# Gate logits of seven batches on VectorE instead of TensorE

## What was changed

In rounds b = 1 to 7 the fills "yt" and "lg" of the batch before are gone. Each of the 32 logits columns of that batch (four tiles, eight experts) is made by one VectorE instruction, a tile of y times a row of the gate's weights, summed over 512 elements; three follow at the end of every step from f = 0 until all are made. Each waits for the one before. The eight rows of gate weights, laid out on the host in the order of y's columns and given as one more input, are broadcast to 128 partitions by DMA, two at a time in a ring. y has four tiles in SBUF in place of two, and ScalarE's copy of a tile waits for the last logit of the same tile of the batch before. The last batch and the state rows keep the path over TensorE (TURNS_LAST). The scratch for GpSimd's DMA descriptors is 4096 in place of 8192, and the first turning of gathered rows stands at step 11 of the ninth round, not 10.

```diff
-        TURNS = {(0, 0): ("yt", 0), (0, 1): ("lg", 0), (0, 2): ("yt", 1), (1, 2): ("lg", 1),
-                 (1, 3): ("yt", 2), (2, 2): ("lg", 2), (2, 3): ("yt", 3), (3, 2): ("lg", 3)}
...
-            else:
-                t |= {k: (*v, b - 1) for k, v in (TURNS_LAST if b == B else TURNS).items()}
+            if b == B:
+                t |= {k: (*v, b - 1) for k, v in TURNS_LAST.items()}
...
+        def y_tile(tt):
+
+            return y_sb[:, tt, :] if tt < 2 else y_more[:, tt - 2, :]
+
+        LOGITS = [(0, 0), (0, 1), (1, 0), (1, 1), (0, 2), (0, 3), (1, 2), (1, 3),
+                  *((e, t) for e in range(2, E) for t in range(TS))]
+        PER_STEP = 3
+
+        def logits_of(b, f):
+
+            return LOGITS[PER_STEP * f:PER_STEP * f + PER_STEP] if 0 < b < B else []
...
+            def load_gate(b, e):
+
+                if b > 1 or e >= 2:
+                    eng.wait_ge(s["logit_made"], logits_until(b - (e < 2), (e - 2) % E, TS - 1))
+                eng.dma_start(gate_ring[:, e % 2, :], gate_v[e].to_broadcast([P, DM])).then_inc(gate_in[e % 2], 16)
...
+                    if b == 0 and f in (8, 9):
+                        load_gate(1, f - 8)
+                    for e in range(E):
+                        if 0 < b < B and gate_step(e) + 1 == f and (e + 2 < E or b + 1 < B):
+                            load_gate(b + (e + 2) // E, (e + 2) % E)
...
             def evac_y(b, tt):
-                n = b * TS + tt
                 eng.wait_ge(s["y_mm"], b * FC + FC)
-                if tt >= 2 or b:
-                    eng.wait_ge(s["yt_ready"], n - 1)
-                    eng.wait_ge(y_stored[tt % 2], b * 32 + (16 if tt >= 2 else 0))
-                eng.activation(y_sb[:, tt % 2, :].rearrange("p (m k c) -> p k m c", k=KC, c=32),
+                if b:
+                    eng.wait_ge(y_stored[tt], b * 16)
+                if b == B:
+                    eng.wait_ge(s["yt_ready"], tt + 1)
+                elif b:
+                    eng.wait_ge(s["logit_made"], logits_until(b, E - 1, tt))
+                eng.activation(y_tile(tt).rearrange("p (m k c) -> p k m c", k=KC, c=32),
...
+            def logit(b, e, t):
+
+                tile = (b - 1) * TS + t
+                eng.wait_ge(s["y_evac"], tile + 1)
+                eng.wait_ge(gate_in[e % 2], 16 * ((b - 1) * (E // 2) + e // 2 + 1))
+                if logits_until(b, e, t) > 1:
+                    eng.wait_ge(s["logit_made"], logits_until(b, e, t) - 1)
+                eng.tensor_tensor_reduce(spill[:, :], y_tile(t), gate_ring[:, e % 2, :], 1.0, 0.0, ALU.mult, ALU.add,
+                                         accum_out=logits[:, tile, e:e + 1]).then_inc(s["logit_made"], 1)
...
+                        for e, t in logits_of(b, f):
+                            logit(b, e, t)
...
-                if f == 10:
+                if f == FC - 1:
                     turn_rows(0, 0)
...
-    nc = _bacc.Bacc("TRN2", target_bir_lowering=False, num_devices=1, dynamic_dma_scratch_size=8192)
+    nc = _bacc.Bacc("TRN2", target_bir_lowering=False, num_devices=1, dynamic_dma_scratch_size=4096)
```

More of the change, by code:

```diff
@@ L13, with attention_gated_experts @@
 P = 128
-def attention_gated_experts(nc, x, state, w_a, w_b, w_out, w_gate, w1, w2, out):
+def attention_gated_experts(nc, x, state, w_a, w_b, w_out, w_gate, w1, w2, gate_rows, out):
     B, H, S, D = x.shape
@@ L60, in attention_gated_experts @@
     wg_v = w_gate.rearrange("(k m c) e -> k c m e", k=KC, c=32)
+    gate_v = gate_rows.rearrange("e (o d) -> e o d", o=1)
     w1_v = w1.rearrange("e (k p) (h c) -> e k h p c", p=P, c=512)
@@ L84, in attention_gated_experts @@
         logits = sb("logits", [P, T, E], F32)
+        y_more = sb("y_more", [P, 2, DM], F32)
+        spill = sb("spill", [P, DM], F32)
+        layers = ExitStack()
+        gate_ring = sb("gate_ring", [P, 2, DM], F32, layers)
+        layers.close()
         x_turned = sb("x_turned", [P, KC, P], F32)
@@ L226, in attention_gated_experts @@
         s = {n: sem(n) for n in (
-            "ident_ready", "zero_ready", "wg_in", "state_in", "w_hi", "w_lo",
+            "ident_ready", "zero_ready", "wg_in", "logit_made", "state_in", "w_hi", "w_lo",
             "fill_done", "fold0_done", "st_ready", "xt_ready", "s1_ready", "s1_max", "s1_sub", "s1_exp", "s1_sum",
@@ L247, in attention_gated_experts @@
         piece_out = [sem(f"piece_out{i}") for i in range(DEEP)]
-        y_stored = [sem(f"y_stored{i}") for i in range(2)]
+        y_stored = [sem(f"y_stored{i}") for i in range(TS)]
+        gate_in = [sem(f"gate_in{i}") for i in range(2)]
         w1_in, w2_in = ([sem(f"{n}_in{i}") for i in range(FLIGHT)] for n in ("w1", "w2"))
-        TURNS = {(0, 0): ("yt", 0), (0, 1): ("lg", 0), (0, 2): ("yt", 1), (1, 2): ("lg", 1),
-                 (1, 3): ("yt", 2), (2, 2): ("lg", 2), (2, 3): ("yt", 3), (3, 2): ("lg", 3)}
         HEADS = {(2, 4): ("xt", 0), (3, 3): ("xt", 1), (4, 0): ("s1", 0), (4, 2): ("s2", 0), (5, 2): ("a2t", 0),
@@ L327, in emptied @@
                     "a2t": ("a2t_ready", b * 2 + a + 1), "sr": ("sread_ready", b * 2 + a + 1),
-                    "yt": ("yt_ready", b * TS + a + 1), "lg": ("lg_ready", b * TS + a + 1),
+                    "yt": ("yt_ready", a + 1), "lg": ("lg_ready", a + 1),
                     "fold": ("sw_lo", lows_until(a))}[kind]
@@ L430, in attention_gated_experts, with logits_until, gate_step @@
         rows_turned = xt[:, 1, :]
+        def y_tile(tt):
[5 more added lines that the diff above has]
+            return LOGITS[PER_STEP * f:PER_STEP * f + PER_STEP] if 0 < b < B else []
+        def logits_until(b, e, t):
+            return (b - 1) * TS * E + LOGITS.index((e, t)) + 1
+        def gate_step(e):
+            return LOGITS.index((e, TS - 1)) // PER_STEP
         def statistics(small):
@@ L436, in store_y @@
             eng.wait_ge(s["y_evac"], b * TS + tt + 1)
-            src = y_sb[:, tt % 2, :]
+            src = y_tile(tt)
             if b == B:
                 for i in range(P // N):
-                    eng.dma_start(y_s[(P // N) * tt + i], src[N * i:N * i + N, :]).then_inc(y_stored[tt % 2], 16)
+                    eng.dma_start(y_s[(P // N) * tt + i], src[N * i:N * i + N, :]).then_inc(y_stored[tt], 16)
             else:
-                eng.dma_start(y_x[b, tt], src).then_inc(y_stored[tt % 2], 16)
+                eng.dma_start(y_x[b, tt], src).then_inc(y_stored[tt], 16)
         def first_matrix(k):
@@ L668, in _ @@
             eng.wait_ge(spans, 16)
-            for i in range(2):
-                eng.wait_ge(y_stored[i], 16 * (B * TS // 2))
+            for i in range(TS):
+                eng.wait_ge(y_stored[i], 16 * B)
             for i in range(DEEP):
@@ L717, in _ @@
             for i in range(2):
-                eng.wait_ge(y_stored[i], 16 * (B * TS // 2) + 16 * (P // N))
+                eng.wait_ge(y_stored[i], 16 * B + 16 * (P // N))
             eng.wait_ge(s["list_ready"], 1)
@@ L1325, in route_early @@
                     eng.wait_ge(s["iota_ready"], 6 + P // N)
-                    eng.wait_ge(s["lg_ready"], T1)
+                    eng.wait_ge(s["lg_ready"], TS)
+                    eng.wait_ge(s["logit_made"], (B - 1) * TS * E)
                     shift(0, T1)
@@ L1415, in _ @@
                 eng.tensor_copy(logits[:, T1 + tt, :], FB[:, tt, 0:E]).then_inc(s["lg_ready"], 1)
-            eng.wait_ge(s["lg_ready"], T)
+            eng.wait_ge(s["lg_ready"], TS + TN)
             shift(T1, T)
@@ L1579, in fill @@
                     for k in range(KC):
-                        last = eng.transpose(bank[:, k * P:k * P + P], y_sb[:, a % 2, k * P:k * P + P], ident[:, :])
+                        last = eng.transpose(bank[:, k * P:k * P + P], y_tile(a)[:, k * P:k * P + P], ident[:, :])
                 if kind == "lg":
-                    eng.wait_ge(s["yt_ready"], b * TS + a + 1)
-                    if a == 0 and b == 0:
+                    eng.wait_ge(s["yt_ready"], a + 1)
+                    if a == 0:
                         eng.wait_ge(s["wg_in"], 16 * KC)
@@ L1804, in _ @@
                 if tt == 0:
-                    eng.wait_ge(s["yt_ready"], T1 + 1)
+                    eng.wait_ge(s["yt_ready"], TS + 1)
                 else:
@@ L1871 @@
         args.append(nc.dram_tensor(f"in_{name}", a.shape, mybir.dt.from_np(a.dtype), kind="ExternalInput").ap())
+    wg = _np.asarray(inputs["moe2_w_gate"])
+    rows = _np.ascontiguousarray(wg.reshape(4, 4, 32, wg.shape[1]).transpose(3, 1, 0, 2).reshape(wg.shape[1], wg.shape[0]))
+    arrays["gate_rows"] = rows
+    args.append(nc.dram_tensor("gate_rows", rows.shape, mybir.dt.from_np(rows.dtype), kind="ExternalInput").ap())
     b, h, s, d = inputs["x"].shape
```

## The program it belongs to

```python
x = attention(x, state)                  # (4608, 512)
y = (x @ w_a) * (x @ w_b) @ w_out        # d_ff 1536
logits = y @ w_gate                      # (4608, 8)
expert_idx = argmax(logits, axis=1)
out[mask_e] = gate_w * (relu(y[mask_e] @ w1[e]) @ w2[e])
```

## Baseline

| | |
|---|---|
| median of three runs | 1292.12 us (1291.82 to 1293.66) |
| the profiled execution, its time | 1291.92 us |
| its span | 1290.2 us |
| TensorE busy | 1271.0 us, 99% |
| VectorE busy | 886.2 us, 69% |
| ScalarE busy | 479.8 us, 37% |
| GpSimd busy | 522.4 us, 40% |
| granted TensorE clock, mean | 0.995 |
| share of the chain of waits on TensorE | 91% |

### Profiler output for the unedited kernel

How to read it: one execution, slowest core, us unless ns; L and a number is a source line. 1 busy time by engine, 2 the same in 40 slices (tenths; PEclk the granted TensorE clock), 3 DMA queues, 4 the chain that set the end, 5 groups by cost and what they waited for, 6 DMA issues and landing times.

```text
span 1290.2 us, 20386 instructions
## 1 busy us (share of the span) xinstructions
PE 1271.0 (99%) x6268; PEld 1047.0 (81%) x6269; DVE 886.2 (69%) x1727; ACT 479.8 (37%) x842; POOL 522.4 (40%) x531
## 2 busy tenths in 40 slices
PE   8999999999999999999999999899999999999998
PEld 5778888888888888878888899678888888888886
DVE  5564476665676664675655656458888888888884
ACT  6663365553464543554524431212222222221222
POOL 0321253443354432444423320445555545555551
PEclk9999999999999999999999999899999999999999
DMA  7232365555456445545436727761496984151120
GB/s 225 65 101 80 115 181 173 160 174 166 126 172 196 147 148 163 164 147 182 152 135 229 262 99 263 257 217 54 145 362 243 336 313 168 49 176 43 49 43 1
DMA packets 130868, 209.09 MB, mean 162 GB/s; under 512 B 49384, under 2 KB 51432, under 8 KB 130792
## 3 DMA queue, kind: packets, MB, share of 16 engines
q1 hardware_dynamic: 84032, 147.76, 33.4%
q10 hardware_dynamic: 38112, 40.51, 10.6%
q0 software_dynamic: 8656, 19.94, 5.0%
HBM read 156.25 MB, written 54.26 MB: 163 GB/s over the span
## 4 chain that ended last, share of the span: by engine, by line
PE 91%; DVE 4%; POOL 1%; issue 1%; ACT 1%; DMA 1%; SPq 0%; ACTq 0%; POOLq 0%; DVEq 0%
PE YB L1710 20%; PE OB L1678 17%; PE HH L1664 16%; PE BB L1643 11%; PE AB L1643 11%; PE FB L1600 4%; PE FB L1571 2%; PE FB L1586 2%; PE FB L1511 2%; PE FB L1580 1%; PE FB L1547 1%; PE FB L1596 1%; DVE SW L1031 1%; POOL xg L692 1%; PE FB L1557 1%
## 5 line engine op out<-in xcount | busy, mean ns | idle before, releaser
L1390 DVE STREAM_TRANSPOSE h_sb<-HH 32x256 f32<-32x256 f32 x576 | 257.0, 446 | 32.8 <-PE HH L1664 24.9
L625 POOL TENSOR_TENSOR raw<-raw,upper 128x512 f32<-128x512 f32 x128 | 167.0, 1305 | 246.7 <-DVE upper L1049 246.7
L1664 PE MATMUL HH<-WS,xgh 128*128 x656 | 206.3, 396 | 0.0
L1678 PE MATMUL OB<-WS,hth 128*128 x640 | 201.3, 396 | 0.0
L1710 PE MATMUL YB<-WOh,gh 128*128 128x512 f32 x408 | 163.6, 401 | 4.8 <-DVE gl L1209 4.8
L1710 PE MATMUL YB<-WOh,gl 128*128 128x512 f32 x408 | 160.0, 392 | 0.0
L1710 PE MATMUL YB<-WOl,gh 128*128 128x512 f32 x408 | 159.7, 392 | 0.0
L1643 PE MATMUL AB<-ATh,SW 128*128 128x512 f32 (+1 forms) x476 | 158.2, 382 | 0.0
L1643 PE MATMUL BB<-ATh,SW 128*128 128x512 f32 (+1 forms) x476 | 157.3, 380 | 0.0
L1031 DVE TENSOR_TENSOR SW<-FB,SW 64x512 fp32r<-64x512 f32 x176 | 121.1, 688 | 49.1 <-ACT SW L797 45.4
L630 POOL TENSOR_TENSOR split_ring<-wr,split_ring 128x512 fp32r<-128x512 f32 x72 | 93.0, 1292 | 149.8 <-ACT split_ring L806 149.8
(11 more groups left out here) (274 smaller groups left out, 2072.7 us busy)
## 6 DMA issues: line engine op xcount, KB each, us to landing
raw<-in_moe_w SPq DMA_DIRECT2D x128, 256.0 KB, 3.2
expert_lows<-raw SPq DMA_DIRECT2D x128, 256.0 KB, 2.1
WS<-in_moe_w SPq DMA_DIRECT2D x64, 512.0 KB, 5.8
WS<-expert_lows SPq DMA_DIRECT2D x64, 512.0 KB, 6.1
wr<-in_moe_w_b ACTq DMA_DIRECT2D x52, 256.0 KB, 2.9
wr<-in_moe_w_a ACTq DMA_DIRECT2D x49, 256.0 KB, 3.1
y_rows<-y_sb ACTq DMA_DIRECT2D x32, 256.0 KB, 3.3
xq<-in_x SPq DMA_DIRECT2D x30, 128.0 KB, 3.1
```

Of the source, the lines that this page charges most:

```text
L625: eng.tensor_tensor(piece, piece, upper[:, :].bitcast(F32), ALU.subtract).then_inc(s["e_lo"], 1)
L1390: last = eng.transpose(inner[rows, part, tokens], src[tokens, part, rows])
L1664: last = eng.matmul(inner_bank(odd)[:, i, :], act[:, k, :], w, start=(k == 0 and m == 0), stop=(k == KC - 1 and m == 2))
L1678: last = eng.matmul(bank, act[:, k, :], w, start=(k == 0 and m == 0), stop=(k == FEC - 1 and m == 2))
```

## Forecast, written ahead of the run

TensorE was taken to set the pace in the seven batches: 1292 us, less 36 of removed work, plus 32 of waits for VectorE, gives 1288 us, in a range of 1263 to 1325 us.

## Timing with the edit

The kernel now needs 7.4% more time.

The changed kernel takes 1388.68 us (1385.05 to 1390.97) against 1292.51 us: a ratio of 1.0741, interval 1.0728 to 1.0753. It is slower by 96 us.

The account below looks back on a forecast made before the run.

Parts of the forecast that it names:

- TensorE's removed work, 1.29 us a tile, 36 us, all on the path: In 28 tiles of seven batches, logits' matmuls and transposes leave TensorE: 5.2 us a batch, 36 us in all.
- A multiply-and-sum costs 0.75 to 1.0 us: On VectorE, 32 multiply-and-sums a batch, some held up by GpSimd's work, add 24 to 32 us a batch.
- VectorE then has 77 to 85 us of work a batch against TensorE's 85.3: Per batch, VectorE's 56.1 us, less 3.2 for copies, plus 24 to 32, gives 77 to 85 us.
- The waits of TensorE come to 4 to 5 us a batch, about 32 us in all: In a batch's middle steps the two first layers' product comes too late and TensorE waits, about 32 us.
- Contention named as a way to end slower, near 1310 us: Each VectorE operation takes 1.0 us or more; VectorE needs some 93 us a batch instead of 90.5.
- Nothing for the loads of the gate's rows: The rows, 256 KB each, eight a batch, use DMA engines busy half of the time; no cost counted.

## Looking back

### Why the prediction was wrong

The main cause of the measured outcome: the 224 multiply-and-sums on VectorE delay the products and bank emptyings that TensorE waits for. They cost 118.5 us in the seven batches, and only 24.7 us are won on TensorE. With the same changed kernel but one tiny copy a tile in place of the multiply-and-sums, the batches ended at 737.6 us, with them at 856.1 us, before the change at 762.3 us. Behind the batches nothing changed (528.8 against 527.9 us). GpSimd has a large part in it: with its subtractions made memsets, all else as in the changed kernel, the batches ended at 780.2 us and the kernel took 1313.5 us, 75 us less; the same edit in the kernel before won 4 us. With multiply-and-sums of 8 columns in place of 512 the batches ended at 780.4 us. These two shares overlap and can't be added.

- *TensorE's removed work, 1.29 us a tile, 36 us, all on the path.* The work was sized about right: with one tiny copy a tile TensorE was busy 600.5 us in the batches, 634.2 before, 34 us less. But it was not all on the path: TensorE was idle 11.5 us there, 1.8 us before, so the batches got 24.7 us shorter. In that kernel VectorE waited 21.7 us for the experts' pieces from DMA, 2.9 us in the changed kernel and less than 1 us before. Whether those waits or the chain over VectorE and ScalarE hold TensorE up was not separated.
- *A multiply-and-sum costs 0.75 to 1.0 us.* As VectorE's busy time this held at its upper end: 0.918 us on the mean, of which 0.23 us are GpSimd's holding, as foreseen, and 0.081 us for the separate read of the accumulator, which the forecast did not have. It also left out the wait for the one before (26.6 us in all, 0.12 us each), so that 1.12 us pass for each. The Trainium skill, "VectorE: DVE Perf Modes", section "Two Vector instructions with no wait between them", counts an operation that also writes its accumulator out as two instructions; the 224 reads of 81 ns agree.
- *VectorE then has 77 to 85 us of work a batch against TensorE's 85.3.* This sum held: 581.4 / 7 = 83 us busy, without the waits between the multiply-and-sums. (The eight copies taken away are 3.4 us and not 3.2, which changes nothing.) But a batch took (856.1 - 126) / 7 = 104 us, so neither engine was full.
- *The waits of TensorE come to 4 to 5 us a batch, about 32 us in all.* This is the step that failed. TensorE stood 84.1 us in the seven batches, 12.0 us a batch, and 11.5 us in all with the tiny copies, so 73 us more. The same matmuls (2985, and 2980 with the tiny copies) were also busy 646.9 us in place of 600.5, 46 us more, for which no term stood. Both together make the 118.5 us, 16.9 us a batch. The sum of work doesn't bound engines that wait on each other in a fixed order. In one step with folds three multiply-and-sums held VectorE from 371.14 to 374.67 us, TensorE stood 2.20 us for a bank, and 5 us later VectorE stood 0.98 us for ScalarE, which had come behind the late TensorE. My reading is that time lost in the heavy middle steps is not made up in the light ones, as there TensorE is the slower: of eighteen stretches of 6 us from 340 to 448 us TensorE fills seven, and in one it is busy 2.62 us. The placing was worth 30 us by the medians: with one multiply-and-sum at three places of a step instead of three at its end the kernel took 1358.8 us, and part of that is fewer waits between them and for GpSimd.
- *Contention named as a way to end slower, near 1310 us.* The right mechanism and nearly the right price, 1.0 us for each, but sized at 18 us of loss where 96 came. It held up 67 of the 224. In 35 of these cases the meeting is arranged: VectorE's mask of a piece of experts' weights releases GpSimd's subtraction, and the multiply-and-sums follow at once. In the other 32 it was the subtraction for the folded layer's weights, which a copy of ScalarE releases. GpSimd's subtractions hold up that mask too (0.46 us on the mean before, 0.58 after), and are held up themselves. A plain sum of the same length with one input, never held up, left the batches at 802.6 us, 53.5 us earlier.
- *The clock* stood in no term. Its granted mean in the batches fell from 1.00 to 0.95, after TensorE's waits. 0.05 x 731 = 37 us is my estimate of the most that it can have cost, part of the 46 us of longer busy time; no run isolated it. The Trainium skill, "TensorE: Matmul & The Clock Gate", section "What's actually happening", says that the slow clock is the default and that activity lifts it. The granted clock of 1.00 in the 6 us that hold the wait of 2.20 us, 0.72 in the next 6 and 1.00 again in the 6 behind agree.
- *Nothing for the loads of the gate's rows.* Not refuted: the batches with these loads and without the multiply-and-sums were 24.7 us shorter than before. But part of TensorE's 11.5 us of idle time in them could be the loads', as no kernel was run without them.

### What to carry to other kernels

Moving work off the engine that sets the pace pays only if the engine that takes it has slack where the first one waits for it; average busy time (56 of 90 us here) doesn't say so, the steps with the densest exchange do. Price an added instruction by the distance from one to the next, accumulator read and wait included, and look at when GpSimd reads SBUF and which instruction sets it to work. When an experiment alters data that steer later stages, compare at a mark in front of them: the three kernels that computed other logits have an end part 14 to 60 us too long.

### What the runs showed of the hardware

- A multiply-and-sum of 8 columns, 0.168 us alone, took up to 1.301 us beside GpSimd's subtraction of 1.29 us: how long it is held is set by the other engine's instruction, not by its own length. In all, 224 of 8 columns were held 52 us and 224 of 512 columns 51 us. Making such instructions short saves their own time and none of the holding.
- A one-input sum of 512 elements took 0.691 us at most under the same GpSimd work. One input alone doesn't spare an instruction: copies of 8 columns from SBUF to SBUF, 0.16 us alone, took 0.65 us on the mean and up to 1.259, and VectorE's mask of 512 columns, 0.423 us in the median, took up to 1.468.
- GpSimd's memsets, which only write, left the 512-column multiply-and-sum at 0.673 to 0.695 us in all 224 cases.
- With two float32 inputs from SBUF and the accumulator, the multiply-and-sum took 0.69 us, no more than a plain 128x512 multiply (0.692 us in the median before the change).
